# Experts' outputs kept with features on rows, with the shares multiplied into the hidden tiles

### What is the reference?

```python
x = np.ascontiguousarray(attn_out.transpose(0, 2, 1, 3)).reshape(B * S, H * D)   # 1536 x 512
# _moe_ref
logits = x @ w_gate
P = np.exp(logits - logits.max())
for _ in range(8):
    P /= P.sum(1, keepdims=True) + 1e-09
    P /= P.sum(0, keepdims=True) + 1e-09
    P *= N / E
for e in range(E):                       # 8 experts, w1[e] 512 x 1024, w2[e] 1024 x 512
    h = np.maximum(x @ w1[e], 0.0)
    out += P[:, e:e + 1] * (h @ w2[e])
# _moe2_ref, on that output
h = x @ w_in                             # 512 x 2048
g = h * (1.0 / (1.0 + np.exp(-1.702 * h)))
return g @ w_out
```

### What does the change do?

For pieces 0 to 31 the down product has its operands exchanged: w2 is stationary and the hidden tile moves, so that an output tile holds 128 features of 512 tokens. A share is then one number per column. So the last Sinkhorn round writes the shares to `lmax_diag`, TensorE turns them, ScalarE copies them, and a DMA stores them in DRAM as a table with a long row for each expert and piece of tokens; other DMAs read an expert's row into all 128 partitions of `shares` (expert 0's into `shares0`). For experts 1 to 7 VectorE multiplies the hidden tile by them, together with the relu (`share_product`), ScalarE casts after that, and VectorE takes the rest as in the gelu pieces; the additions to `acc` lose their scalar. Expert 0's sum is multiplied by GpSimd (before: ScalarE). The 48 transposes go: `acc` is split straight into `xT_hi` and `xT_lo`, the lo parts by VectorE (8 tiles) and GpSimd (4 tiles, ahead of its split of piece 32's weights). In pieces 32 and 33 the order on ScalarE and VectorE changes: gelu tiles go ahead of the sums of x.

```diff
             for j in range(1, PIECES):
                 load_weights(0, j)
-            with sp.Fori(1, NX) as e:
+            load_weights(1, 0)
+            sp.wait_ge(s_pcopy, 1)
+            sp.dma_start(prob_d, lmax_diag[0:E * TT, :]).then_inc(s_pd, 16)
+            sp.wait_ge(s_pd, 16)
+            sp.wait_ge(s_tlo, 2)
+            load_shares(1)
+            first_shares(0)
+            first_shares(1)
+            load_weights(1, 1)
+            sp.wait_ge(s_scl, 4)
+            first_shares(2)
...
+            with sp.Fori(2, E) as e:
+                load_weights(e, 0)
+                sp.wait_ge(s_act, e * (8 * PIECES) - 8 * PIECES)
+                load_shares(e)
...
-            with pool.Fori(1, E) as e:
+            split_weights(PIECES, 0)
+            for i in range(TT):
+                c = i // SUB
+                pool.wait_ge(s_pb0[c], 32 if c == 1 else 16)
+                pool.wait_ge(s_yev, (PIECES - 1) * TT + i + 1)
+                pool.tensor_tensor(out=acc[:, i, :], in0=acc[:, i, :], in1=shares0[:, c % 2, :], op=ALU.mult)\
+                    .then_inc(s_scl, 1)
+            for j in range(1, PIECES):
+                split_weights(PIECES + j, j)
+            with pool.Fori(2, E) as e:
                 for j in range(PIECES):
                     split_weights(e * PIECES + j, j)
+            for n, i in enumerate(X2_POOL):
+                c, k = divmod(i, SUB)
+                pool.wait_ge(s_x2hi, i + 1)
+                pool.tensor_tensor(out=chunk(xT_lo[:, k, :], c), in0=flat(acc[:, i, :], c),
+                                   in1=f32(chunk(xT_hi[:, k, :], c)), op=ALU.subtract).then_inc(s_x2p, 1)
             for s in range(MS, NS):
                 split_weights(s, s, plain=s in PLAIN)
...
+            def shared(s, j, b):
+
+                g = s * 2 + b
+                if b == 0:
+                    copy_pair(g, j, b)
+                first_part(s, j, b, 0)
+                copy_sum(g, j, b)
+                first_part(s, j, b, 1)
+                first_part(s, j, b, 2)
+                if b == 0:
+                    copy_pair(g + 1, j, 1)
+                first_part(s, j, b, 3)
...
-            act.wait_ge(s_sink, SINK_BASE + 8 * SINK_ROUNDS)
-            scale_first(range(TB))
+            act.wait_ge(s_pturn, 1)
+            nc.scalar.copy(lmax_diag[0:E * TT, :], spot(PIECES - 1, 3)[0:E * TT, 0:P]).then_inc(s_pcopy, 1)
...
-            second_tokens(range(TB))
+            for i in range(TT):
+                c, k = divmod(i, SUB)
+                act.wait_ge(s_yev, (MS - 1) * TT + i + 1)
+                nc.scalar.copy(chunk(xT_hi[:, k, :], c), flat(acc[:, i, :], c)).then_inc(s_x2hi, 1)
...
+            def share_product(g, j, b, n):
+
+                tile, at = parts(j, b)[ORDER[n]], b * S + ORDER[n] % 2 * TH
+                dve.wait_ge(s_add, g * 5 + (n + 2))
+                nc.vector.scalar_tensor_tensor(out=tile, in0=tile, scalar=0.0, in1=shares[:, at:at + TH],
+                                               op0=ALU.max, op1=ALU.mult).then_inc(s_act, 1)
...
-                        share = prob[:, i, e:e + 1] if isinstance(e, int) else prob[:, i, bass.ds(e, 1)]
-                        last = nc.vector.scalar_tensor_tensor(out=acc[:, i, :], in0=y, scalar=share,
-                                                              in1=acc[:, i, :], op0=ALU.mult, op1=ALU.add)
+                    last = nc.vector.tensor_tensor(out=acc[:, i, :], in0=y, in1=acc[:, i, :], op=ALU.add)
...
             dve.wait_ge(s_w1lo, 2 * MS)
-            second_tokens(range(TB, TB + 3))
-            gelu_product(2 * MS, MS, 0, 0)
-            second_tokens(range(TB + 3, TT))
-            gelu_rest(2 * MS, MS, 0, 0)
-            for n in range(1, 4):
+            for n in range(4):
                 gelu_product(2 * MS, MS, 0, n)
                 gelu_rest(2 * MS, MS, 0, n)
             dve.sem_inc(s_add, 5)
             difference(0, B12, B11)
+            gelu_plain(MS, MS, 1)
             mix_t2(0, 1)
...
                     if b == 0 and t >= 4:
-                        pe.wait_ge(s_hlo, g * 4 + (4 + t - 3))
+                        pe.wait_ge(s_hlo, g * 4 + (7 if experts else 4 + t - 3))
...
                     for f in range(2):
+                        if experts:
+                            dst = flat(spot(j, DOWN[b][t])[:, :], c)
+                            rows = slice(k * P, (k + 1) * P)
+                            w_hi, w_lo = w2_hi[:, j % 2, f, rows], w2_lo[:, j % 2, f, rows]
+                            x_hi, x_lo = ((x[:, :, f, BANK:S] if c == 1 else x[:, c // 2, f, 0:BANK])
+                                          for x in (hid_hi, hid_lo))
+                            pe.matmul(dst, w_hi, x_hi, start=(f == 0), stop=False)
+                            pe.matmul(dst, w_hi, x_lo, start=False, stop=False)
+                            last = pe.matmul(dst, w_lo, x_hi, start=False, stop=(f == 1))
+                            continue
...
-                    if last and j == PIECES - 1:
-                        down(s, j, 1, between=lambda t: turn_tokens(((0, 1), (2,), (3,), (4,), (5,), ())[t]))
-                    else:
-                        down(s, j, 1)
+                    down(s, j, 1)
...
                     if s == MS:
-                        pe.wait_ge(s_x2lo, TB * (b + 1))
-                        up_plain(s, s, b, None if b else lambda n: turn_tokens(((6, 7, 8), (9, 10, 11), (), ())[n]))
+                        pe.wait_ge(s_x2p, len(X2_POOL))
+                        pe.wait_ge(s_x2lo, TT - len(X2_POOL) if b else 2 * SUB - len(X2_POOL))
+                        up_plain(s, s, b)
```

More of the change, by code:

```diff
@@ L145, in attention_moe_ffn @@
         kept = sb(moe, "kept", [P, B, 2, TH])
+        shares0 = sb(moe, "shares0", [P, 2, BANK])
+        shares = kept[:, :, :, :].rearrange("p b k n -> p (b k n)")
         mix_x = w_sum[:, :, :, :].rearrange("p m k n -> p (m k n)").rearrange("p (k n) -> p k n", k=2)
@@ L218, in attention_moe_ffn @@
         s_scl = sem("s_scl")
-        s_x2t = sem("s_x2t")
+        s_pturn = sem("s_pturn")
+        s_pcopy = sem("s_pcopy")
+        s_pd = sem("s_pd")
+        s_pb = [sem(f"s_pb{b}") for b in range(B)]
+        s_pb0 = [sem(f"s_pb0{c}") for c in range(CH)]
+        s_x2p = sem("s_x2p")
         s_x2hi = sem("s_x2hi")
@@ L251, in parts, with chunk, flat @@
             return roles(j, b)[0:4]
-        def x2_bank(t):
-            return spot(MS - 1, (7, 6, 7, 6, 7, 6, 0, 1, 2, 3, 0, 1)[t])
+        prob_d = nc.dram_tensor("prob_d", (E * TT, P), F32, kind="Internal").ap()
+        X2_POOL = (1, 3, 5, 7)
+        def chunk(x, c):
+            both = x.rearrange("p (b n) -> p b n", b=B)
+            return both[:, :, BANK:S] if c == 1 else both[:, c // 2, 0:BANK]
+        def flat(x, c):
+            return x.rearrange("p (b n) -> p b n", b=B) if c == 1 else x
         ROUNDS = ((0, "end"), (1, "down"), (1, "end"), (2, "up"), (2, "down"), (2, "end"), (3, "up"), (3, "down"))
@@ L329, in load_weights, with load_shares, first_shares @@
                 sp.dma_start(raw_dn[:, :, :].rearrange("p f n -> p (f n)"), piece(w_down)).then_inc(s_rdn, 16)
+            table = prob_d.rearrange("(e t) p -> e (t p)", e=E)
+            def load_shares(e):
+                row = table[e:e + 1] if isinstance(e, int) else table[bass.ds(e, 1)]
+                for b in range(B):
+                    toks = slice(b * S, (b + 1) * S)
+                    sp.dma_start(shares[:, toks], row[:, toks].to_broadcast([P, S])).then_inc(s_pb[b], 16)
+            def first_shares(c):
+                for b in ((0, 1) if c == 1 else (c // 2,)):
+                    size = BANK // 2 if c == 1 else BANK
+                    at = b * size if c == 1 else 0
+                    tok = b * S + (BANK if c == 1 else 0)
+                    sp.dma_start(shares0[:, c % 2, at:at + size],
+                                 table[0:1, tok:tok + size].to_broadcast([P, size])).then_inc(s_pb0[c], 16)
             for j in range(1, PIECES):
                 load_weights(0, j)
-            with sp.Fori(1, NX) as e:
+            load_weights(1, 0)
[9 more added lines that the diff above has]
+            first_shares(2)
+            for j in range(2, PIECES):
+                load_weights(1, j)
+            with sp.Fori(2, E) as e:
[3 more added lines that the diff above has]
+                for j in range(1, PIECES):
+                    load_weights(e, j)
+            with sp.Fori(E, NX) as e:
                 for j in range(PIECES):
@@ L588, in sigmoid @@
                 if done:
-                    act.wait_ge(s_act, done - 4 + n + 1)
+                    act.wait_ge(s_act, (MS - PIECES) * 8 + done - 4 + n + 1)
                 nc.scalar.activation(spare[:, n, :], parts(j, b)[ORDER[n]], ACT.Sigmoid, scale=GELU_RATE)\
@@ L593, in first_part @@
             def first_part(s, j, b, n):
-                act.wait_ge(s_act, (s - MS) * 8 + b * 4 + n + 1)
```

(138 more changed lines are left out.)

### What does the profiler show before the change?

The page is one execution under the profiler, slowest core; times in us unless marked ns, Lnnn a source line. Parts: engine busy times, 40 slices in busy tenths (PEclk is TensorE's granted clock), DMA queues, the critical chain, the costliest instruction groups (busy, mean ns, idle before and its releaser), DMA issues.

```text
span 1366.1 us, 21107 instructions
## 1 busy us (share of the span) xinstructions
PE 1353.2 (99%) x7190; PEld 1207.8 (88%) x7190; DVE 863.9 (63%) x1625; ACT 494.4 (36%) x1015; POOL 394.7 (29%) x297
## 2 busy tenths in 40 slices
PE   8999999999999999999999999999999999999999
PEld 6778999999999999999999999999999998888888
DVE  6768676656655555565655555565565578666666
ACT  6863224333322222333332222333333245443332
POOL 2340322222333322222233332222223210233320
PEclk9999999999999999999999999999999999999999
DMA  7501000101011110000001110000000110011102
GB/s 257 207 32 32 32 31 32 32 31 32 32 35 43 46 31 31 31 31 31 31 31 45 38 41 31 31 31 31 32 32 31 48 46 1 31 32 46 36 13 93
DMA packets 19090, 60.73 MB, mean 44 GB/s; under 512 B 2624, under 2 KB 3648, under 8 KB 18496
## 3 DMA queue, kind: packets, MB, share of 16 engines
q1 hardware_dynamic: 19008, 59.80, 12.9%
HBM read 56.64 MB, written 3.15 MB: 44 GB/s over the span
## 4 chain that ended last, share of the span: by engine, by line
PE 96%; DVE 2%; ACT 1%; POOL 0%; issue 0%; DMA 0%; POOLq 0%; ACTq 0%; DVEq 0%
PE bank L1385 16%; PE bank L1386 16%; PE bank L1387 16%; PE bank L1326 14%; PE bank L1329 14%; PE bank L1328 14%; PE bank L1470 2%; PE bank L1455 2%; PE bank L1435 2%; PE bank L1479 0%; PE bank L1588 0%; POOL bias L360 0%; PE bank L1289 0%; DVE bank L1030 0%; DMA cnt_i<-counts 0%
## 5 line engine op out<-in xcount | busy, mean ns | idle before, releaser
L1385 PE MATMUL bank<-w_hi,hid_hi 128*128 128x512 f32 x960 | 374.5, 390 | 1.3 <-DVE hid_lo L1035 1.3
L1386 PE MATMUL bank<-w_lo,hid_hi 128*128 128x512 f32 x960 | 373.8, 389 | 0.0
L1387 PE MATMUL bank<-w_hi,hid_lo 128*128 128x512 f32 x960 | 373.7, 389 | 0.0
L1113 DVE SCALAR_TENSOR_TENSOR acc<-bank,prob,acc 128x512 f32<-128x512 f32 x336 | 252.0, 750 | 178.1 <-PE bank L1387 176.3
L416 POOL TENSOR_TENSOR w_lo<-raw_up,w_hi 128x1024 fp32r<-128x1024 f32 x40 | 97.2, 2430 | 787.0 <-ACT w_hi L446 787.0
L1326 PE MATMUL bank<-xT_hi,w_hi 128*128 128x384 f32 x704 | 237.8, 338 | 4.4 <-issue 2.3
L1329 PE MATMUL bank<-xT_hi,w_lo 128*128 128x384 f32 x704 | 237.2, 337 | 0.0
L1328 PE MATMUL bank<-xT_lo,w_hi 128*128 128x384 f32 x704 | 236.7, 336 | 0.0
L554 ACT COPY spare<-bank 128x384 f32<-128x384 f32 x72 | 34.5, 479 | 527.1 <-PE bank L1329 527.1
L1385 PEld LDWEIGHTS bank<-w_hi,hid_hi 128*128 128x128 f32 x960 | 180.2, 188 | 37.9 <-issue 2.0
L1387 PEld LDWEIGHTS bank<-w_hi,hid_lo 128*128 128x128 f32 x960 | 180.2, 188 | 37.6
(11 more groups left out here) (123 smaller groups left out, 1513.3 us busy)
## 6 DMA issues: line engine op xcount, KB each, us to landing
raw_up<-w_up SPq DMA_DIRECT2D x40, 512.0 KB, 3.2
raw_dn<-w_down SPq DMA_DIRECT2D x40, 512.0 KB, 3.3
k_sb<-k_band SPq DMA_DIRECT2D x6, 512.0 KB, 6.9
v_sb<-v_band SPq DMA_DIRECT2D x6, 512.0 KB, 7.7
y<-acc SPq DMA_DIRECT2D x12, 256.0 KB, 2.1
q_sb<-qT SPq DMA_DIRECT2D x8, 256.0 KB, 4.6
k_sb<-k_band SPq DMA_DIRECT2D x2, 1024.0 KB, 10.9
v_sb<-v_band SPq DMA_DIRECT2D x2, 1024.0 KB, 13.0
```

The costliest lines, as they stand in the source:

```text
L1113: last = nc.vector.scalar_tensor_tensor(out=acc[:, i, :], in0=y, scalar=share, in1=acc[:, i, :], op0=ALU.mult, op1=ALU.add)
L1385: pe.matmul(dst, hi, w2_hi[:, j % 2, f, :], start=(f == 0), stop=False)
L1386: pe.matmul(dst, hi, w2_lo[:, j % 2, f, :], start=False, stop=False)
L1387: last = pe.matmul(dst, lo, w2_hi[:, j % 2, f, :], start=False, stop=(f == 1))
```

### How fast was the old version?

| | |
|---|---|
| time, median of 3 runs | 1367.52 us (1367.42 to 1369.19) |
| time of the profiled execution | 1367.98 us |
| its span in the trace | 1366.1 us |
| granted TensorE clock, mean | 0.999 |
| TensorE matmuls busy | 1353.2 us (99%) |
| VectorE busy | 863.9 us (63%) |
| ScalarE busy | 494.4 us (36%) |
| GpSimd busy | 394.7 us (29%) |
| chain that ended last | TensorE 96%, VectorE 2%, ScalarE 1% |

### Faster or slower?

The edit hardly moved the run time (+0.27%).

The changed kernel takes 1371.05 us (median of 10 runs, 1370.88 to 1372.84), the kernel before 1367.42 us beside it. The ratio is 1.0027, with a 95% interval of 1.0019 to 1.0035: slower by 0.27%, where 0.6% faster was forecast.

The account below looks back on a forecast made before the run. TensorE, busy 99% of the span, was taken to bound the kernel. Transposes 5.2 plus waits 2.5 minus 0.1 for a new transpose, plus 0.4 for switches, gave 8.0 us: 1359.5 us, 0.6% faster, between 1357.0 and 1363.0 us.

Parts of the forecast that it names:

- the 48 transposes are worth 5.2 us: TensorE's stream before the change: 48 transposes at about 0.109 us each, 5.2 us together, would go.
- 0.4 us more for switches between transposes and matmuls: TensorE's stream: about 0.4 us more saved because switches between transposes and matmuls also go.
- the exchange of operands is neutral for TensorE: Down product of the expert pieces: number of matmuls and their 512 columns stay, so no change in time.
- VectorE's added products lie off the path: Expert pieces: eight products a piece, about 0.5 us; VectorE nears 41 us in 60, as in gelu pieces; no cost.
- The forecast's case on the slower side: Expert pieces: fuller VectorE delivers hidden rests late, TensorE waits 0.4 us in 28 pieces, 11 us, about 1371 us; slower 0.04.
- the two waits of 2.5 us after the join: TensorE right after the join: 1.3 us for a gelu rest and 1.2 us for copies of outputs would go.
- 8.0 us were forecast: Total gain: 5.2 + 2.5 - 0.1 = 7.6 us, plus about 0.4 us for switches.
- GpSimd's work costs nothing, or up to 1 us by a late w_lo: GpSimd: twelve multiplications take 15 us from 22 us idle; four subtractions delay piece 32's w_lo, costing up to 1 us.

### Why was the prediction wrong?

**The cause.** Two delays on VectorE that reach TensorE cost 9.5 us, more than the 6.0 us by which pieces 31 and 32 got shorter. The larger is in the expert pieces: 27 of them take 31.14 instead of 30.96 us, 4.9 us in all, because `pair_sum` for the second batch stands behind a hidden rest that waits for ScalarE. (`pair_sum` is a sum that VectorE must have read out of a bank before TensorE may overwrite the bank.) With that one instruction moved ahead of the rest, and nothing else changed, the kernel took 1365.94 us instead of 1371.05, and the pieces 30.96 us. The other is in piece 33, 4.6 us longer, because VectorE reaches its gelu tiles late. With GpSimd's weight splits moved away from VectorE's sums of x the kernel took 1367.67 us. With both moves it took 1362.27 us, against 1367.60 us of the kernel before: 0.4% faster. Of the 11.5 us by which the measured time lies above the forecast, the moves show the cause of 8.8.

**Step: the 48 transposes are worth 5.2 us, and 0.4 us more for switches between transposes and matmuls. Right.** The down product of piece 31 was 19.27 us and the up product of piece 32 was 19.37 us. Without transposes the same products take 16.33 and 16.72 us: 5.6 us of TensorE's stream. That the 0.4 us beyond 5.2 come from the switches no row shows apart. Piece 31's down product took 17.07 us in the changed kernel: TensorE stood at its end for piece 32's w_lo, which takes back 0.7 us.

**Step: the exchange of operands is neutral for TensorE. Right.** The down product took 16.33 us in either form, the tiles whose moving operand lies in two blocks of 256 tokens included. That rules it out as a cause of the slower pieces.

**Step: VectorE's added products lie off the path, because the gelu pieces have the same load and TensorE is full there. Wrong, and the largest single error.** The load came out as forecast (39.2 us of 58), but a load says nothing on which wait ends last. Four products a batch push `pair_sum`, which TensorE wants before it may overwrite a bank in the second batch's up product, to 12.0 us into the piece, where it was 10.2 us into it before, and TensorE stands for about 0.2 us. The comparison with the gelu pieces held the answer: there the same weight load waits for `pair_sum`, and a gelu piece took 31.24 us, not 30.96, in the kernel before already. Its waits from 1170 to 1300 us have

```profile
PEld bank L1326 <- DVE pair_sum L1043: 1.4, 4, 0.3
```

A busy share of 59.98 in 60 us hid it, since a matmul's row is 0.33 us long while the next starts 0.17 us behind it, and a gap of 0.1 us between starts leaves no idle time. The forecast's case on the slower side, with a chance of 0.04, had the fuller VectorE deliver hidden rests late, 0.4 us in each of 28 pieces, 11 us and about 1371 us. It had the right engine and the wrong instruction: TensorE waited in no such piece for a hidden rest but for `pair_sum`, and the loss was 0.18 us a piece. That 1371 us is also the measured time is luck, since the join, where this case saw no loss, makes up the rest.

**Step: the two waits of 2.5 us after the join vanish. Wrong: they moved and grew.** The down product of piece 32 fell from 19.29 to 17.92 us, but piece 33 rose from 33.05 to 37.64 us. The waits for hidden rests after the join were 1.3 us and are 5.0 us; only the 1.2 us for the copies of outputs went. Pieces 31 to 33 became 1.4 us shorter together, where 8.0 us were forecast. From the join to the last gelu tile of piece 33 VectorE, not TensorE, sets the pace: its sums of x, gelu products and rests form one chain, with ScalarE's casts between them. Gelu tiles pulled ahead push sums into piece 33, and TensorE, rid of its transposes, arrives earlier and waits. With the old order from the second batch of piece 32 on the kernel took 1373.94 us, so this move does help, by 2.9 us, as long as two of the sums are stretched; without that it was not tried.

**Step: GpSimd's work costs nothing, or up to 1 us by a late w_lo. Right on w_lo, but the larger cost was left out.** TensorE's wait for w_lo at the join was 0.6 us, and the multiplications of expert 0's sum took GpSimd 1.26 us each while piece 4, beside them, took 31.14 us like the others. The cost that the forecast put at nothing came through VectorE: two sums of x stretched from 0.96 to 3.07 and 3.08 us beside GpSimd's splits. With the splits moved the same sums read

```profile
1119.49 0.95 DVE L1203 TENSOR_TENSOR w_sum<-xT_hi 128x768 f32<-128x768 f32 x1
1120.47 0.96 DVE L1205 TENSOR_TENSOR w_sum<-xT_lo,w_sum 128x768 f32<-128x768 f32 x1
1121.46 0.96 DVE L1206 TENSOR_TENSOR w_sum<-w_sum,xT_lo 128x768 f32<-128x768 f32 x1
```

and the kernel gained 3.4 us. In the kernel before the split of the turned tiles ran beside the same GpSimd work unharmed, at 0.69 us a tile (GpSimd's w_lo from 1106.31 on):

```profile
1107.13 1.89 DVE L1222 TENSOR_TENSOR xT_lo<-bank,xT_hi 128x512 fp32r<-128x512 f32 x3 [2.73 <-ACT xT_hi L695]
```

It read one operand from PSUM. The changed kernel reads both from SBUF, and that form shows the stretch:

```profile
1103.67 2.89 DVE L1298 TENSOR_TENSOR xT_lo<-acc,xT_hi 128x512 fp32r<-128x512 f32 x1
1106.49 0.68 DVE L1187 TENSOR_TENSOR acc<-bank,acc 128x512 f32<-128x512 f32 x1
```

The second row, with a bank as one operand, is not stretched beside GpSimd's split of 1105.95 to 1108.86. The Trainium skill, page "SBUF — State Buffer", section "Who interferes with whom", says that a VectorE instruction with two SBUF inputs contends with a GpSimd instruction that reads SBUF, and that one with at most one SBUF input, outside VectorE's two-port modes, does not; the trace agrees. The same page of the Trainium skill, section "SBUF: two separate sides", calls this an exclusive lock held for the whole instruction. By that, the sum that starts at 1119.87 would wait for the split that ends at 1122.13, take its 0.96 us and end at 1123.09; it ended at 1122.94, so the trace agrees within 0.15 us.

**What is left.** With both moves made the kernel is still 2.8 us above the 1359.5 us forecast, and piece 33 is 2.6 us longer than in the kernel before. Pieces 31 to 33 give 5.3 of the 8.0 us forecast. In piece 33 VectorE forms two sums and three rests of x (4.9 us) between the two batches' gelu tiles, and the last tile's rest comes 1.6 us after TensorE wants it. That these 2.6 us are VectorE's chain alone is read from the trace; it was not tried apart. Nor were the two moves of GpSimd's splits tried one by one, so their shares in the 3.4 us are open, as is the part of ScalarE, whose cast of piece 33's weights moved with them.

### What carries over to other kernels?

Where an engine is busy 99% with overlapping instructions, count the time between two starts of the same instruction in neighbouring stages: 0.18 us a stage is hidden in the busy share and adds up. When work is added to an engine beside the critical one, follow each instruction that the critical engine waits for, above all the one that frees a bank, and put it ahead of instructions that wait for a third engine. When a subtraction's operand moves from PSUM to SBUF, look at what GpSimd reads at that time.

### What did the runs show of the hardware?

- VectorE subtractions and additions of two SBUF operands took 3.07 and 3.08 us beside a GpSimd subtraction, and 0.96 us without one. GpSimd's own took 2.65 and 3.15 us there, and 2.43 us alone.
- An fp32r matmul whose moving operand lies in two blocks of 256 columns, the second starting 1536 columns behind the first, costs what one with 512 columns in a row costs: the down product took 16.33 us before, with 512 columns in a row throughout, and 16.33 us after, with such blocks in a third of its tiles.
